# A ring of five half-expert weight slots, with most sorted token tiles kept in memory

**Trace summary.** How to read it: one execution, slowest core, us unless ns; L and a number is a source line. 1 busy time by engine, 2 the same in 40 slices (tenths; PEclk the granted TensorE clock), 3 DMA queues, 4 the chain that set the end, 5 groups by cost and what they waited for, 6 DMA issues and landing times.

```text
span 900.3 us, 15155 instructions
## 1 busy us (share of the span) xinstructions
PE 839.2 (93%) x5141; PEld 767.0 (85%) x5142; DVE 345.9 (38%) x681; ACT 262.9 (29%) x502; POOL 286.9 (32%) x274
## 2 busy tenths in 40 slices
PE   7999999997599985899999999489999999999998
PEld 6999999997488864788888788389999999999997
DVE  5544567888444250223342311435122322313121
ACT  6665555654122210121221212223111111112111
POOL 4453324441375567863563600211000010100000
PEclk9999999999699996999999999889999999999999
DMA  4753625542475879993778602200101011000000
GB/s 135 237 161 89 179 91 173 183 135 84 122 245 175 278 258 302 287 304 123 264 259 312 209 13 94 67 27 24 47 24 47 12 36 35 22 36 0 36 1 35
DMA packets 63211, 116.24 MB, mean 129 GB/s; under 512 B 8192, under 2 KB 20736, under 8 KB 63040
## 3 DMA queue, kind: packets, MB, share of 16 engines
q1 hardware_dynamic: 42256, 57.85, 19.9%
q0 software_dynamic: 16384, 44.96, 15.8%
q10 hardware_dynamic: 4528, 12.85, 3.9%
HBM read 99.65 MB, written 15.99 MB: 128 GB/s over the span
## 4 chain that ended last, share of the span: by engine, by line
PE 84%; DMA 6%; DVE 4%; POOL 3%; issue 2%; SPq 0%; ACT 0%; POOLq 0%; DVEq 0%
PE up L788 8%; PE up L789 8%; PE up L790 8%; PE kv L584 6%; PE nd L636 6%; PE hp L716 5%; PE hp L718 4%; PE hp L717 4%; PE yp L741 4%; PE yp L743 4%; PE yp L742 4%; DMA stage<-w 4%; POOL w L415 2%; PE pj L559 2%; PE op L806 2%
## 5 line engine op out<-in xcount | busy, mean ns | idle before, releaser
L415 POOL TENSOR_TENSOR w<-stage,w 128x512 fp32r<-128x512 f32 x128 | 161.7, 1289 | 99.5 <-DMA stage<-w 94.8
L788 PE MATMUL up<-yh,wh 128*128 128x384 f32 x432 | 146.3, 339 | 1.4 <-DVE yl L1320 1.4
L790 PE MATMUL up<-yh,wl 128*128 128x384 f32 x432 | 145.2, 336 | 0.0
L789 PE MATMUL up<-yl,wh 128*128 128x384 f32 x432 | 145.1, 336 | 0.0
L534 POOL DMA_INDIRECT yg<-ys,pos x18 | 25.4, 1411 | 247.3 <-PE yt L773 184.0
L716 PE MATMUL hp<-w,xh 128*128 x200 | 82.5, 412 | 20.8 <-POOL w L415 18.7
L788 PEld LDWEIGHTS up<-yh,wh 128*128 128x128 f32 x432 | 81.8, 189 | 2.0 <-DVE yl L1320 1.8
L1332 DVE TENSOR_TENSOR m<-up,m 128x384 f32<-128x384 f32 x36 | 20.1, 557 | 164.4 <-PE up L790 164.4
L741 PE MATMUL yp<-w,hh 128*128 x200 | 80.4, 402 | 1.9 <-DVE hl L1274 1.9
L789 PEld LDWEIGHTS up<-yl,wh 128*128 128x128 f32 x432 | 81.8, 189 | 0.2
L790 PEld LDWEIGHTS up<-yh,wl 128*128 128x128 f32 x432 | 81.7, 189 | 0.0
(11 more groups left out here) (192 smaller groups left out, 1507.1 us busy)
## 6 DMA issues: line engine op xcount, KB each, us to landing
w<-w POOLq DMA_DIRECT2D x32, 1024.0 KB, 7.7
stage<-w SPq DMA_DIRECT2D x128, 256.0 KB, 3.3
ys<-yo ACTq DMA_DIRECT2D x25, 256.0 KB, 3.7
kr<-kx SPq DMA_DIRECT2D x24, 192.0 KB, 3.2
vs<-v SPq DMA_DIRECT2D x24, 192.0 KB, 2.6
qr<-qx SPq DMA_DIRECT2D x18, 256.0 KB, 2.9
xd<-xo SPq DMA_DIRECT2D x18, 256.0 KB, 2.0
w_raw<-w ACTq DMA_DIRECT2D x1, 4608.0 KB, 17.7
```

Source lines behind the costliest of these rows:

```text
L415: nc.gpsimd.tensor_tensor(w[:, slot, 2 * k + 1, cols], stage[:, c % NS, :], w[:, slot, 2 * k, cols], ALU.subtract).then_inc((w1_split, w2_ ...
L788: nc.tensor.matmul(into, wh[:, fm, k, j, :], yh[:, odd, k, :], start=k == 0, stop=False)
L789: nc.tensor.matmul(into, wh[:, fm, k, j, :], yl[:, odd, k, :], start=False, stop=False)
L790: last = nc.tensor.matmul(into, wl[:, fm, k, j, :], yh[:, odd, k, :], start=False, stop=k == KD - 1)
```

**Starting point.**

- time, median of 3 runs: 902.67 us (902.13 to 902.73)
- profiled execution: its time: 901.89 us
- profiled execution: span: 900.3 us
- TensorE (PE) busy: 839.2 us, 93% of the span
- GpSimd (POOL) busy: 286.9 us, 32%
- VectorE (DVE) busy: 345.9 us, 38%
- ScalarE (ACT) busy: 262.9 us, 29%
- weight load on PE (PEld): 767.0 us, 85%
- granted TensorE clock, mean: 0.97
- DMA traffic: 116.24 MB, mean 129 GB/s
- chain that ended last: PE 84%, DMA 6%, DVE 4%, POOL 3%, issue 2%

**Computes.**

```python
# attention: phi(x) = [exp(p), exp(-p)], p = x@w_phi - max|x@w_phi|
num = einsum(q_p, einsum(k_p, v));  x = num / (q_p . sum(k_p) + 1e-6)
# experts: index = argmax of cosine similarity / tau
for e in range(8):
    h = maximum(x[mask] @ w1[e], 0)          # 512 -> 1024
    out[mask] = gate * (h @ w2[e])           # 1024 -> 512
# last block
h = maximum(maximum(x @ w1, x @ w2), x @ w3) # 512 -> 768, three times
out = h @ w_out                              # 768 -> 512
```

**Modification.**

- `w` becomes a ring of five half-expert slots; half n (even: w1, odd: w2 of the expert in place n // 2) lies in slot n % 5 and is loaded once half n - 5 has been used.
- Three further halves of the same size bring the last block's weights (`wx`, rearranged on the host) through the same ring and the same low-part subtraction on GpSimd; the splits on ScalarE and VectorE are gone.
- Only eight tiles lie in `xt`. Tiles 8 to 23 are gathered into `passing`, which occupies the memory of the fifth slot, and tile 24 into `last_row`; SyncE writes them to `xs` in memory, and ScalarE loads them one by one.
- The copy `xc` of each tile is gone, and the tile loops are unrolled.

```diff
@@ memory
-        xt = keep("xt", [P, TILES, D])
+                a("slots_0_to_3_again", [P, 8, HC])
+                passing = a("passing", [P, 2 * XR, D])
-            w = m("w", [P, 2, 4, KD * FF], F32R)
-            xc = m("xc", [P, D])
+            w = m("w", [P, SLOTS, 2, HC], F32R)          # SLOTS = 5
+            xt = m("xt", [P, XR, D])                     # XR = 8
@@ SyncE
-            for c in range(WC):
-                stage_raw(1, 1, 1, c, False)
+            def pass_on(first, last, tiles):
+                for t in range(max(first, last - 4), last):
+                    sp.wait_ge(passed_in[t % 4], 16 * ((t - XR) // 4 + 1))
+                sp.dma_start(xs[first * P:last * P, :].rearrange("(t p) n -> p t n", p=P), tiles
+                             ).then_inc(sorted_in, 16)
+
+            for c in range(NS):
+                stage_raw(3, c, 1)
+            pass_on(XR, 2 * XR, passing[:, 0:XR, :])
+            for c in range(NS, WC):
+                stage_raw(3, c, 1)
+            pass_on(2 * XR, 3 * XR, passing[:, XR:2 * XR, :])
+            pass_on(3 * XR, TILES, last_row[:, :, :])
@@ GpSimd
+            def weight_high(m, expert=None):
+                if m >= SLOTS:
+                    earlier, k = divmod(m - SLOTS, 2)
+                    tiles = pool.value_load(table[0:1, DONE + earlier:DONE + earlier + 1], min_val=1,
+                                            max_val=TILES + 1)
+                    pool.wait_ge((w1_used, w2_used)[k], tiles)
...
-            weight_high(1, 1, 1, 1, False)
-            gather_tiles(TA, 2 * TA)
+            weight_high(3, 1)
+            gather_tiles(XR, 2 * XR)
             for c in range(WC):
-                weight_low(1, 1, 1, c)
-            gather_tiles(2 * TA, TILES)
+                weight_low(3, c)
+            gather_tiles(2 * XR, TILES)
             expert = order_expert(2)
-            weight_high(2, expert, 0, 0, True)
-            for c in range(WC):
-                weight_low(2, 0, 0, c)
-            weight_high(2, expert, 0, 1, True)
...
+            pool.wait_ge(sorted_in, 48)
+            weight_high(4, expert)
+            for n in range(5, HALVES + 1):               # HALVES = 19
+                if n < 2 * E:
+                    if n % 2 == 0:
+                        expert = order_expert(n // 2)
+                    weight_high(n, expert)
+                elif n < HALVES:
+                    weight_high(n)
                 for c in range(WC):
+                    weight_low(n - 1, c)
@@ TensorE
             def turn_tile(t):
-                pe.wait_ge(xc_set, t + 1)
+                if t < XR:
+                    pe.wait_ge(xt_in[t], 16)
+                else:
+                    pe.wait_ge(xs_in[t % XR], 16 * (t // XR))
...
+            def weights(order, k, cols):
+                slot = (order * 2 + k) % SLOTS
+                return (w[:, ds(slot, 1), level, cols].rearrange("p s n -> p (s n)") for level in (HI, LO))
...
-            with pe.Fori(2, TILES - 1) as t:
-                expert_up(t, False)
-                turn_tile(t + 1)
-                expert_down(t - 1, False)
+            for t in range(TILES):
+                expert_up(t)
+                if t + 1 < TILES:
+                    turn_tile(t + 1)
+                if t == 0:
+                    invert(1)
+                else:
+                    expert_down(t - 1)
                 turn_hidden(t)
@@ ScalarE
+            def load_tile(t):
+                act.wait_ge(xt_turned, t - XR + 1)
+                act.wait_ge(sorted_in, 48)
+                act.dma_start(xt[:, t % XR, :], xs[t * P:(t + 1) * P, :]).then_inc(xs_in[t % XR], 16)
...
+            for t in range(TILES):
+                relu(t, t == 0)
+                if t + 1 < TILES:
+                    x_high(t + 1, False)
+                h_high(t, t == 0)
+                if t == 0:
...
+                else:
+                    store_tile(t - 1)
+                    if XR <= t + AHEAD + 3 < TILES:      # AHEAD = 3
+                        load_tile(t + AHEAD + 3)
-                    if first and fm < 3:
-                        w_high(3 + fm)
@@ VectorE
-            def x_copy(t, first):
...
-            for fm in range(3):
-                w_low(fm)
```

More of the change, by code:

```diff
@@ L38, in strided, with program @@
     return bass.AP(start.tensor, start.offset, [start.ap[0]] + [list(d) for d in dims])
-def program(nc, kx, qx, v, w_bd, emb_bd, tau, w1, w2, w123, w_out, xd, ys, out):
+def program(nc, kx, qx, v, w_bd, emb_bd, tau, w1, w2, wx, xd, xs, ys, out):
     UNITS, THIRDS, _, TT = kx.shape
@@ L74, in program @@
     QR = 3
-    XG = 8
+    XR = 8
+    SLOTS = 5
+    HC = KD * FF
+    HALVES = 2 * E + FM // 2
+    AHEAD = 3
+    UC = KD * 3 * P
+    assert TILES == 3 * XR + 1
     assert HD == 64 and FT == P and CH == 9 and D == 512 and FF == 1024 and E == 8
@@ L95, in program @@
         ORDER, EXPERT, DONE = 0, 32, 40
[L98 to L118, removed]
-        xt = keep("xt", [P, TILES, D])
-        W_PLACES = FM * KD * 3 * P // D
+        last_row = keep("last_row", [P, 1, D])
+        lgz = keep("lgz", [P, T, E])
+        soft = keep("soft", [P, T, E])
+        gs = keep("gs", [P, 6, T])
         with ExitStack() as ctx_m:
@@ L169, in program @@
                 wbh = a("wbh", [P, 2 * FT], F32R)
+                qr = a("qr", [P, QR, KD, P])
+                cen = a("cen", [P, 2, 4, FT])
+                wbl = a("wbl", [P, 2 * FT], F32R)
+                one_f = a("one_f", [P, P])
+                kts = a("kts", [P, 2, 2, FT])
+                kvs = a("kvs", [P, UNITS, 2, 2, 2 * VE])
+                kp = a("kp", [P, 3, 2, 4, FT])
+                qp = kp
             with ExitStack() as ctx:
                 a = sbuf_in(ctx)
[L172 to L176, removed]
-            w = m("w", [P, 2, 4, KD * FF], F32R)
-            W1H, W1L, W2H, W2L = range(4)
-            xc = m("xc", [P, D])
+                a("slots_0_to_2_again", [P, 6, HC])
+                row_b = a("row_b", [P, T, P], BF16)
+            with ExitStack() as ctx:
+                f = sbuf_in(ctx)
+                f("slots_0_to_3", [P, 8, HC])
+                yg = f("yg", [P, G3, D])
+                yh = f("yh", [P, 2, KD, GT], F32R)
+                yl = f("yl", [P, 2, KD, GT], F32R)
+                fh = f("fh", [P, FM, GT], F32R)
+                fl = f("fl", [P, FM, GT], F32R)
+                m1 = f("m1", [P, GT])
+                m2 = f("m2", [P, 2, GT])
+                m3 = f("m3", [P, 2, GT])
+                os_ = f("os_", [P, 2, D])
+            with ExitStack() as ctx:
+                a = sbuf_in(ctx)
+                a("slots_0_to_3_again", [P, 8, HC])
+                passing = a("passing", [P, 2 * XR, D])
+            w = m("w", [P, SLOTS, 2, HC], F32R)
+            HI, LO = range(2)
+            xt = m("xt", [P, XR, D])
             xh = m("xh", [P, KD, P], F32R)
@@ L185, in program, with half, up_weight, out_weight @@
             yo = m("yo", [P, D])
[L186 to L199, removed]
+        def half(n):
+            return n % SLOTS
+        def up_weight(level, fm, k, j):
+            at = fm % 2 * UC + (k * 3 + j) * P
+            return w[:, half(2 * E + fm // 2), level, at:at + P]
+        def out_weight(level, fm):
+            at = 2 * UC + fm % 2 * D
+            return w[:, half(2 * E + fm // 2), level, at:at + D]
         with ExitStack() as ctx:
@@ L254, in program @@
         stage_in = [sem(f"stage_in{i}") for i in range(NS)]
[L255 to L260, removed]
+        hi_in = [[sem(f"hi_in{i}{k}") for k in range(2)] for i in range(2)]
+        xt_in = [sem(f"xt_in{i}") for i in range(XR)]
+        passed_in = [sem(f"passed_in{i}") for i in range(4)]
+        sorted_in = sem("sorted_in")
+        xs_in = [sem(f"xs_in{i}") for i in range(XR)]
+        w_low, w1_used, w2_used = (sem(n) for n in ("w_low", "w1_used", "w2_used"))
+        xt_turned, x_hi, x_lo, hid_done, hid_relu, hid_turned, h_hi, h_lo, y_out, ys_in = (
+            sem(n) for n in ("xt_turned", "x_hi", "x_lo", "hid_done", "hid_relu", "hid_turned", "h_hi",
                              "h_lo", "y_out", "ys_in"))
-        wraw_in, wsplit_hi, wsplit_lo, woraw_in, osplit_hi, osplit_lo = (
-            sem(n) for n in ("wraw_in", "wsplit_hi", "wsplit_lo", "woraw_in", "osplit_hi", "osplit_lo"))
         gathered = [sem(f"gathered{i}") for i in range(G3)]
@@ L302, in store_x, with stage_raw @@
                              ).then_inc(x_in[t % XO], 16)
[L304 to L312, removed]
+            def stage_raw(m, c, expert=None):
+                q = m * WC + c
+                if q >= NS:
+                    sp.wait_ge(w_low, q - NS + 1)
+                if m >= 2 * E:
+                    src = wx[m - 2 * E, :, c * PC:(c + 1) * PC]
+                elif m % 2 == 0:
                     src = w1[ds(expert, 1), c // 2 * P:(c // 2 + 1) * P, c % 2 * PC:(c % 2 + 1) * PC]
+                    src = src.rearrange("e p n -> (e p) n")
                 else:
```

(175 more changed lines are left out.)

94 lines of the change are left out of this document (18 added, 76 removed).

**Estimate beforehand.** The prediction took the kernel as bound by the tensor engine, idle in the expert stage only for late weights. Its terms, +22 - 18.7 + 7, gave about +10 us; it forecast 911 us, range 900 to 919.

**Outcome.** New time over old: 1.0081, so slower.

| | before | after |
|---|---|---|
| time, median | 902.73 us (902.13 to 907.64) | 910.51 us (908.12 to 914.89) |
| ratio | 1 | 1.0081 (95% interval 1.0053 to 1.0110) |
| span of the profiled execution | 900.3 us | 907.1 us |
| that execution's time | 901.89 us | 908.8 us |
| DMA traffic | 116.24 MB | 131.70 MB |

The account below looks back on a forecast made before the run.

Parts of the forecast that it names:

- The schedule behind it: Sorted-tile write: low parts end near 281 us, gathers near 293, write complete near 305; TensorE out of work from about 284.
- the 2 MB write: First 2 MB of sorted tiles, on the staged chunks' queue: about 8 us at 4.6 MB in 17.7 us, delaying low parts.
- +22 - 18.7 + 7: TensorE, expert stage: 22 us new stop, minus 18.7 us weight waits removed, plus about 7 us remaining; about +10 us.
- 22 us stop of ScalarE: ScalarE's tile 8 load waits for the write, holding tile 3's relu; TensorE stands some 22 us from about 284.
- the remaining 7 us: Weight waits before tile 8 and the next expert: fifth slot starts near 305, not 291; further halves wait for late tiles.
- moving the last block's splits earns nothing: Last block's splits on ScalarE and VectorE ended no tensor wait, so moving them was to gain nothing.
- The other side: Write done by about 291 us through overlap: stall 7 us, most of 18.7 gained, about 893 us; faster overall had chance 0.12.

**Why the prediction came out as it did, and where its account failed.**

**The cause.** The kernel is slower because its weight supply starts later. The fifth slot lies in the memory of the gathered tiles, so its first load waits until they are written out: 302.0 us instead of 291.2. With the written copy left out and the tiles gathered straight into the ring of eight, that load could start at 264.5 us and the kernel took 891.83 us; the same kernel with the load held back to 303.2 us took 918.65 us. Count the weight halves from 0 (w1 and w2 of each expert in turn): half 4 is the first one into the fifth slot, half 8 is w1 of the fifth expert. A half is ready when GpSimd has made the last of its low parts. In all seven kernels TensorE's last wait for weights of over 1 us ended 0.2 to 0.3 us after half 8 was ready, and the time followed that moment:

| kernel | fifth slot starts (before: third expert's w1) | half 8 ready | span | span - half 8 |
|---|---|---|---|---|
| before | 291.2 | 377.6 | 900.3 | 522.7 |
| the change | 302.0 | 386.2 | 907.1 | 520.9 |
| loads from the copy three tiles later | 303.0 | 385.1 | 908.0 | 522.9 |
| and the first write behind the chunks | 296.6 | 380.0 | 901.6 | 521.6 |
| no written copy, gathers into the ring | 264.5 | 368.2 | 890.8 | 522.6 |
| the same, ScalarE held | 262.8 | 375.5 | 897.7 | 522.2 |
| no written copy, start held back | 303.2 | 394.2 | 916.4 | 522.2 |

(Times in us, of the profiled executions; the last column is a subtraction.) Half 8 moves over 26 us, the rest by 2. The start doesn't set half 8 alone: where tiles are gathered between the loads, the same start of 303 us gave half 8 9 us later than where they aren't (394.2 and 385.1).

**Forecast 911 us, slower: measured 910.51.** The schedule behind it held: low parts done near 281 (279.6), last gather issued near 293 (291.2), write complete near 305 (301.4), TensorE standing some 22 us (19.0, from 283.4 to 302.5), 7 us of weight waits left (6.9). Each date came 1 to 4 us early; the 2 MB write, taken as 8 us, measured 8.0 for the first and 7.0 for the second. That the number came out within 0.5 us is in part luck: the sum gave +10.3 us, on 902.67 some 913 us, and 911 was forecast. With the measured terms it is +19.0 - 18.7 + 6.9 = +7.2 us, against 7.8 us by the medians.

**The step that failed: "+22 - 18.7 + 7".** The sum sets a 22 us stop of ScalarE against weight waits that go but for a remainder. As a ledger of TensorE's idle time it holds. As an account of what costs what it doesn't. With ScalarE's loads of the sorted tiles moved three tiles later, behind the write, the 19.0 us stop vanished and the kernel took 910.27 us, the same; TensorE then stood 24.3 us for weights. The stop (283 to 302 us) delays TensorE but hardly the supply: half 6, w1 of the fourth expert, was ready near 353.8 us in both kernels, and half 8 at 386.2 us with the stop and 385.1 without. So the stop makes TensorE come 19 us later to weights that would have kept it waiting anyway, 17.7 us for half 6 alone. A reader of the sum would have repaired ScalarE's queue and gained nothing. Where the supply does wait for used slots, a stop costs: in the kernel with no written copy and an early start, a stop of 7.9 us made GpSimd wait 17.7 instead of 6.75 us for a slot and cost 10.9 us by the medians (6.9 by the profiled spans).

**The reason given for the remaining 7 us** missed as well. The further halves were to wait for tiles that are late themselves, and TensorE to wait before tile 8 and at the next expert. GpSimd's waits for used slots were only 1.0 us, and TensorE had one wait, 6.9 us, at the fifth expert. It comes from the late start and from slower rounds of the supply, below.

**That moving the last block's splits earns nothing** holds by the profile: no tensor wait on those splits stood in the trace before, and with them moved TensorE's waits behind the expert stage are nearly as they were (8.4 us and 4.3 us before, 7.7 us and 3.8 us after). It wasn't tried alone.

**The other side, a write finished by about 291 us and then 893 us,** was priced too low, by an estimate. Starting the fifth slot 6.5 us earlier, by issuing the first write behind the staged chunks, gained 4.8 us; at that rate the 10.8 us would give some 8 us, about 902.5. Gained in full they give a span of 907.1 - 10.8, near 896. Even a start at 264.5 us gave 891.83 us, there with gathers between the loads.

**What the ring gives, and what takes it back.** GpSimd's waits for used slots fell from 10.5 to 1.0 us between 308 and 355 us, in part because the loads came later anyway. The start cost 10.8 us. Half 4 was ready 15.5 us late, as the load of half 5 was now issued ahead of its low parts and GpSimd waited longer for half 4's data; half 8 was 8.6 us late. Half 8 followed half 5 by 49.0 us, against 47.8 before. Without the waits for used slots in that stretch (1.0 and 3.7 us) it is 47.9 against 44.1 us, so the rounds themselves became 3.8 us slower, and this takes back more than the ring saved there. In the kernel with late loads and the first write behind the chunks it was 45.6 us, with no such wait. Between 300 and 400 us the changed kernel moved 317 GB/s and the one before 277 GB/s; whether the added traffic is what slows the rounds wasn't tested.

The Trainium skill bears on the transfers: "DMA: Bandwidth & Descriptors" (Issuing engines are not separate DMA queues) states that transfers started by any engine interleave on the same 16 DMA engines. The trace agrees: between 302 and 309 us of the changed kernel the queues of GpSimd, SyncE and ScalarE moved 1.38, 0.51 and 0.28 MB, and a 256 KB store that ScalarE issued at 304.72 took 7.8 us to land, against a median of 4.7. The delay of the low parts is another one, within SyncE's own queue: with four chunks issued behind the 2 MB write GpSimd waited 6.57 us for the next chunk, and with the write behind the chunks it didn't wait there.

**What to carry to other kernels.**

When a new stop on one engine is found, ask what TensorE would wait for if the stop were gone: a stop that delays TensorE but not the supply is taken off the next wait for the supply, and removing it may return nothing. A deeper ring can lose by a late start what it gains in depth: a slot whose memory is on loan to another stage should be given back ahead of the moment when the supply would have begun without it. Where the supply is bound to one in-order queue, look at what stands between its loads: with one gather of 1.1 us ahead of the load half 8 was ready 17.4 and 17.6 us after half 7, in the two kernels without a written copy; with no gather there, in the kernel with late loads and the first write behind the chunks, it was 15.7 us. How much of this is the time in the queue and how much the gather's own data isn't shown.

**What the runs showed of the hardware.**

Before the change VectorE copied each tile within on-chip memory. Beside a run of GpSimd subtractions the copy took 5.74 us, without one 0.42 us (GpSimd's next began at 450.87). Timelines of VectorE and GpSimd, before:

```profile
423.88 5.74 DVE L1265 COPY xc<-xt 128x512 f32 x1
424.32 5.02 POOL L415 TENSOR_TENSOR w<-stage,w 128x512 fp32r<-128x512 f32 x4
...
448.47 0.42 DVE L1265 COPY xc<-xt 128x512 f32 x1
```

The first copy ended 0.3 us after the four subtractions did, though its recorded start lies 0.44 us ahead of theirs. A VectorE copy out of PSUM kept its 0.69 us beside GpSimd's subtractions, as here after the change:

```profile
437.72 0.69 DVE L1256 COPY yo<-yp 128x512 f32<-128x512 f32 x1 [4.13 <-PE yp L759]
```

```profile
435.12 3.78 POOL L441 TENSOR_TENSOR w<-stage,w 128x512 fp32r<-128x512 f32 x3
```

The Trainium skill, "SBUF — State Buffer" (SBUF: two separate sides), states that GpSimd and a VectorE instruction in a two-port mode share one pair of ports under an exclusive lock, that the one which starts first holds it for the whole instruction, and that the other is fully blocked. The trace agrees on the block; but it lasted for a run of four instructions, not for one, and the copy with the earlier recorded start was the one held. TensorE waited for no such copy between 340 and 700 us; what its removal is worth alone wasn't tested.

TensorE restarted after its 19 us stop at half the granted clock. The changed kernel by stretches (columns: stretch, us, busy us of PE, PEld, DVE, ACT, POOL, PEclk, DMA share, GB/s):

```profile
270.00:280.00 10.00, 10.00 (x52) 8.36 (x51) 1.98 (x3) 1.08 (x2) 5.32 (x5) 1.00 0.63 209
...
290.00:300.00 10.00, 0.00 (x0) 0.00 (x0) 0.00 (x0) 0.00 (x0) 1.00 (x1) 0.50 0.85 297
300.00:310.00 10.00, 7.47 (x27) 6.06 (x28) 2.48 (x4) 3.34 (x6) 3.18 (x5) 0.65 0.98 321
310.00:320.00 10.00, 10.00 (x52) 8.34 (x51) 2.67 (x4) 2.15 (x4) 7.71 (x7) 1.00 1.16 387
```

0.50 is the level of 1.2 GHz and 1.00 that of 2.4 GHz. Up to the stop at 283.4 us it was 1.00; from the restart to 306 us it was 0.50, and from 308 us 1.00 again.
